# GpSimd's loop over expert blocks, nested in rounds of four, with the last waits for its scatters and gathers on ScalarE

## The chip, the core and the metric

One core of one Trainium2 chip runs the whole program. The metric is device time in microseconds, the median of three runs. A profiled execution gives the trace; its span is the time from the first to the last instruction on the core.

## What is computed

Three stages in float32, one after the other: an attention over a local window of 16 and over summaries of blocks of 32 keys, a dense layer with the maximum of three products, and a mixture of eight experts that picks one expert for each token that computes at all. The last stage is the one in which the change lies:

```python
skip_score = x @ w_skip
do_compute = skip_score > 0
out = x.copy()
...
xc = x[do_compute]
logits = xc @ w_gate
e_idx = np.argmax(logits, axis=1)
...
for e in range(E):
    mask = e_idx == e
    ...
    h = np.maximum(xc[mask] @ w1[e], 0.0)
    y[mask] = gate_w[mask, None] * (h @ w2[e])
out[do_compute] = xc + y
```

There are 1536 tokens of 512 numbers, and each expert has two matrices of 512 x 1024.

## The kernel before, in words

Each engine has its own program, written out by hand in one function of the block, and the programs meet at semaphores. The attention is done in 24 steps, and the dense layer in groups of 256 tokens between them. Rows of the dense layer's result are stored twice by SyncE's queue: into the output, and into a scratch array `x_rows`.

For the experts, the tokens are sorted into blocks of 128 that share an expert. Three blocks (EB = 3) of the expert with most tokens are written out ahead. The rest is a loop: their number `total` is known only on the chip, so PE, ACT (ScalarE), DVE (VectorE) and POOL (GpSimd) each load it into a register (`total_blocks`, line 382) and run a loop over MAXB = 19 blocks with an If inside that passes over the blocks from `total` on. The loops have lines 887 and 888 on PE, 1072 and 1073 on ACT, 1593 and 1594 on DVE, 1708 and 1709 on POOL.

For one block POOL does three things. `result_stored` (lines 1685 to 1687) waits until the scatter of the block before has landed and allows DVE to overwrite `index_now` (semaphore `result_left`). `gather_next` (lines 1669 to 1672, with `gather` from 1662) waits until the rows of the next block have been used and issues an indirect DMA for the block after it, `x_rows` to `rows`. `scatter` (lines 1678 to 1683) waits for DVE's sum of line 1376 and issues an indirect DMA, `result` to the output. Both DMAs go through POOL's own queue. An indirect DMA adds 16 to its semaphore when it has landed, `gathered` or `scattered`.

After its loop POOL waits for all scatters (line 1713), adds one to `result_left` (1714; no engine waits for that one), and waits for all gathers (1716). Then the block ends, on every engine, with a DRAIN and a barrier that POOL collects and releases; the trace puts these instructions down to line 74. The other engines have nothing between their loops and that end.

Of the kernel before, what the change touches and what calls it, by code (L numbers as in the profile page):

```python
# [51 lines left out]
ECH = 8  # L52
ECOLS = 1024
MAXB = NT + NE - 1
NB = MAXB + 2
SCALE = 1.0 / 8.0
AHEAD = 1
EB = 3
# [14 lines left out]
def program(nc, dram, out):  # L73
    with ExitStack() as ctx:
        def sem(name):
            return ctx.enter_context(nc.semaphore(name))
# [7 lines left out]
        def place(name, shape, dt=F32, region="top"):  # L84
            n = 2 if dt == BF16 else 4
            for s in shape[1:]:
                n *= s
            t = nc.alloc_sbuf_tensor_at(name, shape, dt, offset=at[region])
            at[region] += (n + 63) // 64 * 64
            return t  # L90
# [69 lines left out]
        iota_p = place("iota_p", [P, P])  # L160
        iota_b = place("iota_b", [P, NB])
        iota_e = place("iota_e", [P, NE])
# [59 lines left out]
        first = place("first", [P, NT], F32, "tables")  # L222
# [29 lines left out]
        row_hot = place("row_hot", [P, NT, P], BF16, "tables")  # L252
        blk_hot = place("blk_hot", [P, NT, NB], F32, "tables")
        places = place("places", [P, NT, 2, NB], BF16, "tables")
        gates_at = place("gates_at", [P, NT, GPARTS, NB], BF16, "tables")
        found = place("found", [P, 2, NB], F32, "tables")
        gates_found = place("gates_found", [P, GPARTS, NB], F32, "tables")
        token = place("token", [P, NB], F32, "tables")
# [19 lines left out]
        def part_of(chunk, which, a=0, n=ECOLS):  # L278

            return chunk[:, a:a + SET + n][:, bass.ds(which, n)]  # L280

        def set_of(number):

            return (number + 1) % 2 * SET
# [80 lines left out]
        index_moved, gathered = sem("index_moved"), sem("gathered")  # L365
# [5 lines left out]
        index_kept, scattered = sem("index_kept"), sem("scattered")  # L371
        gather_begun, scatter_begun, result_left = sem("gather_begun"), sem("scatter_begun"), sem("result_left")
# [3 lines left out]
        def entry(eng, n, column, top):  # L376


            return eng.value_load(table[0:1, bass.ds(n, 1), column:column + 1], min_val=0, max_val=top)

        def total_blocks(eng):
            return eng.value_load(totals[0:1, 0:1], min_val=0, max_val=MAXB)

# [170 lines left out]
        def _(pe):  # L554
# [331 lines left out]
            total = total_blocks(pe)  # L886
            with pe.Fori(0, MAXB) as n:
                with pe.If(n < total):
# [18 lines left out]
        def _(act):  # L907
# [89 lines left out]
            def rows_hi(b):  # L997
                act.wait_ge(rows_turned, b + 1)
                act.copy(r_hi[:], ps_rows_t[:]).then_inc(r_hi_done, 1)

            def up_hi(b, half):
                act.wait_ge(up_turned, 2 * b + half + 1)
                act.copy(u_hi[:, half * KD:(half + 1) * KD, :], ps_up_t[half][:]).then_inc(u_hi_done, 1)  # L1003

            def relu(b, half):
                act.wait_ge(up_done, AHEAD + 2 * b + half + 1)
                act.activation(up[:, half * 512:(half + 1) * 512], ps_up[half][:], ACT.Relu).then_inc(relu_done, 1)  # L1007
# [5 lines left out]
            def expert_hi(number, chunks):  # L1013

                for c in chunks:
                    act.wait_ge(e_raw_in[c], 16 * (number + 2))
                    act.copy(part_of(e_parts[0][c], set_of(number + 1)), part_of(e_raw[c], set_of(number + 1))
                             ).then_inc(e_hi_done, 1)
# [52 lines left out]
            total = total_blocks(act)  # L1071
            with act.Fori(0, MAXB) as n:
                with act.If(n < total):
                    ends = entry(act, n, 0, 1)
                    alone = entry(act, n, 2, 1)
                    nears = entry(act, n, 3, 1)
                    na = entry(act, n, 1, NE - 1)
                    relu(EB + n, 0)
                    up_hi(EB + n, 0)
                    relu(EB + n, 1)  # L1080
                    with act.If(alone > 0):
                        expert_hi(na, range(4))
                    with act.If(ends > 0):
                        expert_hi(na, range(4, 5))
                    up_hi(EB + n, 1)
                    rows_hi(EB + n + 1)
                    with act.If(ends > 0):
                        expert_hi(na, range(5, ECH))
                    with act.If(nears > 0):
                        expert_hi(na, range(4))  # L1090


        @block.vector
        def _(dve):
# [497 lines left out]
            total = total_blocks(dve)  # L1592
            with dve.Fori(0, MAXB) as n:
                with dve.If(n < total):
# [23 lines left out]
        def _(pool):  # L1618
# [43 lines left out]
            def gather(b, tokens=T):  # L1662
                pool.wait_ge(index_moved, b + 1)
                pool.sem_inc(gather_begun, 1)
                pool.indirect_dma_start(rows[:], None, x_rows[0:tokens, :],  # L1665
                                        bass.IndirectOffsetOnAxis(ap=index_next[:, 0:1], axis=0),
                                        bounds_check=tokens - 1, oob_is_err=False).then_inc(gathered, 16)

            def gather_next(b, tokens=T):
                pool.wait_ge(rows_turned, b)  # L1670
                pool.wait_ge(rows_kept, b)
                gather(b, tokens)
# [5 lines left out]
            def scatter(b):  # L1678
                pool.wait_ge(result_done, AHEAD + b + 1)
                pool.sem_inc(scatter_begun, 1)  # L1680
                pool.indirect_dma_start(  # L1681
                    out, bass.IndirectOffsetOnAxis(ap=index_now[:, 0:1], axis=0), result[:], None,
                    bounds_check=T - 1, oob_is_err=False).then_inc(scattered, 16)

            def result_stored(b):
                pool.wait_ge(scattered, 16 * b)
                pool.sem_inc(result_left, 1)
# [17 lines left out]
                    scatter(b)  # L1705
            pool.wait_ge(tables_done, 1)
            total = total_blocks(pool)
            with pool.Fori(0, MAXB) as n:
                with pool.If(n < total):
                    result_stored(EB + n)  # L1710
                    gather_next(EB + n + 2)
                    scatter(EB + n)
            pool.wait_ge(scattered, 16 * (total + EB))
            pool.sem_inc(result_left, 1)

            pool.wait_ge(gathered, 16 * (total + EB + 2))


# [65 lines left out]
```

## Time and profile before

| | us |
|---|---|
| runs | 481.23, 480.56, 481.12 (median 481.12) |
| the profiled execution | 481.13 |
| its span | 479.3 |
| PE busy | 452.5 (94%) |
| DVE busy | 223.3 (47%) |
| ACT busy | 177.3 (37%) |
| POOL busy | 74.0 (15%) |

The profile gives the busy time of each engine, a chain of waits followed back from the last instruction, and groups of instructions by line. Names with a q (POOLq, DVEq) are an engine's sequencer: moves, register sums, branches, semaphore steps and DRAIN, which are not counted as busy. Times in rows of a line are starts in us from the span's start, durations in ns.

### The profile page before, as it was taken

What the parts mean: (1) busy time and instruction counts of PE and PEld (TensorE: products, weight loads), DVE (VectorE), ACT (ScalarE), POOL (GpSimd) and SP (SyncE); (2) the same over time, 40 slices, a digit from 0 to 9 for tenths busy, and PEclk for the clock granted to TensorE, in tenths of its full rate; (3) what the DMA queues carried; (4) which work ended last, traced back from release to release, by engine and by line L of the source; (5) the groups of instructions that cost most, each with busy time, mean ns of one, the idle gap of its engine ahead of it and who ended that gap; (6) DMA issues with size and microseconds to landing.
All of it is one profiled execution on the core that took longest, in us unless ns stands there. A gap on an engine that the chain in (4) does not pass through costs nothing. (4 is left out here: it accounts for less than half of the span.)

```text
span 479.3 us, 10384 instructions
## 1 busy us (share of the span) xinstructions
PE 452.5 (94%) x3478; PEld 391.9 (82%) x3479; DVE 223.3 (47%) x563; ACT 177.3 (37%) x462; POOL 74.0 (15%) x81
## 2 busy tenths in 40 slices
PE   1789899999999999999999999999999999999992
PEld 1589889997999899889989997878777777877772
DVE  5867844454344234424323574753222222274751
ACT  2785533443334333333322542222222222354540
POOL 0300732220000000100000000212111111111111
PEclk9999999999999999999999999999999999999998
DMA  8998132510300030020014612192110111116300
GB/s 268 326 303 263 52 107 61 202 48 28 116 29 29 29 116 29 30 104 1 1 44 154 244 53 81 31 370 69 36 38 32 40 44 44 39 44 249 142 0 2
DMA packets 20674, 46.70 MB, mean 97 GB/s; under 512 B 3756, under 2 KB 7468, under 8 KB 20640
## 3 DMA queue, kind: packets, MB, share of 16 engines
q1 hardware_dynamic: 18240, 39.99, 24.9%
q0 software_dynamic: 2400, 6.24, 4.0%
q8 instruction: 23, 0.38, 0.3%
q14 instruction: 11, 0.09, 0.1%
HBM read 37.89 MB, written 9.96 MB: 100 GB/s over the span
## 5 line engine op out<-in xcount | busy, mean ns | idle before, releaser
L668 PE MATMUL bank<-x_hi,w_hi 128*128 128x256 f32 x432 | 127.4, 295 | 2.8 <-DVE w_lo L1151 1.9
L668 PE MATMUL bank<-x_hi,w_lo 128*128 128x256 f32 x432 | 122.1, 283 | 0.0
L668 PE MATMUL bank<-x_lo,w_hi 128*128 128x256 f32 x432 | 122.1, 283 | 0.0
L668 PEld LDWEIGHTS bank<-x_hi,w_hi 128*128 128x128 f32 x432 | 82.4, 191 | 7.2 <-DVE w_lo L1151 2.5
L668 PEld LDWEIGHTS bank<-x_lo,w_hi 128*128 128x128 f32 x432 | 82.6, 191 | 0.0
L668 PEld LDWEIGHTS bank<-x_hi,w_lo 128*128 128x128 f32 x432 | 82.5, 191 | 0.0
L1622 POOL TENSOR_TENSOR probs<-probs,rowinv 128x480 f32<-128x480 f32 x24 | 23.7, 986 | 189.7 <-DVE rowinv L1136 189.7
L1354 DVE TENSOR_TENSOR u_lo<-bank,u_hi 128x512 fp32r<-128x512 f32 x28 | 19.4, 691 | 65.8 <-ACT u_hi L1003 65.8
L971 ACT COPY h_a<-bank 128x256 f32<-128x256 f32 x36 | 13.4, 373 | 85.4 <-PE bank L668 85.4
L1007 ACT ACTIVATE up<-bank 128x512 f32<-128x512 f32 x28 | 16.8, 599 | 76.2 <-PE bank L785 57.7
L1665 POOL DMA_INDIRECT rows<-x_rows,index_next x16 | 16.6, 1039 | 177.4 <-DVE index_next L1359 120.9
L912 ACT ACTIVATE probs<-probs,negmax 128x120 f32<-128x120 f32 x96 | 36.7, 386 | 17.5 <-DVE negmax L1129 17.5
L795 PE MATMUL pair<-e_hi,u_hi 128*128 x88 | 36.4, 414 | 0.2
L785 PE MATMUL bank<-e_hi,r_hi 128*128 x88 | 35.5, 403 | 0.1
L785 PE MATMUL bank<-e_lo,r_hi 128*128 x88 | 35.4, 402 | 0.0
L1184 DVE TENSOR_TENSOR h_m<-h_a,bank 128x256 f32<-128x256 f32 x36 | 15.1, 420 | 42.7 <-PE bank L668 40.7
L795 PE MATMUL pair<-e_hi,u_lo 128*128 x88 | 34.6, 393 | 0.0
L795 PE MATMUL pair<-e_lo,u_hi 128*128 x88 | 34.4, 391 | 0.0
L785 PE MATMUL bank<-e_hi,r_lo 128*128 x88 | 34.3, 390 | 0.0
L683 PE MATMUL bank<-w_hi,h_hi 128*128 128x512 f32 x72 | 29.3, 407 | 0.0
L683 PE MATMUL bank<-w_lo,h_hi 128*128 128x512 f32 x72 | 28.1, 391 | 0.0
L683 PE MATMUL bank<-w_hi,h_lo 128*128 128x512 f32 x72 | 28.1, 391 | 0.0
(240 smaller groups left out, 789.9 us busy)
## 6 DMA issues: line engine op xcount, KB each, us to landing
e_raw<-experts_dram SPq DMA_DIRECT2D x24, 512.0 KB, 7.7
w_raw<-ffn_w_dram SPq DMA_DIRECT2D x7, 768.0 KB, 13.6
v_w<-v_dram SPq DMA_DIRECT2D x24, 192.0 KB, 3.3
k_all<-k_all_dram SPq DMA_DIRECT2D x8, 400.0 KB, 4.8
q_t<-q_dram SPq DMA_DIRECT2D x24, 128.0 KB, 4.2
x_rows<-y_rows SPq DMA_DIRECT2D x12, 256.0 KB, 2.8
out_dram<-y_rows SPq DMA_DIRECT2D x12, 256.0 KB, 3.3
v_nat<-v_nat_dram SPq DMA_DIRECT2D x3, 512.0 KB, 8.0
```

The lines of the kernel that those rows point to most:

```text
L668: mm = pe.matmul(ring_of(gr, n)[:, 0:GT], w_parts[a][:, f, (w * KD + k) * P:(w * KD + k + 1) * P], x_parts[c][:, gr % XS, k, :], start=i = ...
L683: mm = pe.matmul(ring_of(gr, UPS + t), h_parts[a][:, k, t * P:(t + 1) * P], w_parts[c][:, KF + k // 3, k % 3 * DM:(k % 3 + 1) * DM], start ...
L785: mm = pe.matmul(ps_up[half][:], (r_hi, r_lo)[a][:, k, :], part_of(e_parts[c][k], set_of(na), half * 512, 512), start=i == 0, stop=i == 3 ...
L795: mm = pe.matmul(ps_down[:], (u_hi, u_lo)[a][:, f, :], part_of(e_parts[c][KD + f // 2], set_of(na), f % 2 * DM, DM), start=(f == 0 and a + ...
L912: last = act.activation(probs[r][:, i, :], probs[r][:, i, :], ACT.Exp, bias=negmax[:, r, i:i + 1], accum_out=rowsum[:, r, i:i + 1])
L971: act.copy(h_a[:], ring_of(gr, n)[:, 0:GT]).then_inc(h_a_done, 1)
L1007: act.activation(up[:, half * 512:(half + 1) * 512], ps_up[half][:], ACT.Relu).then_inc(relu_done, 1)
L1184: dve.tensor_tensor(h_m[f % 2][:], h_a[:], ring_of(gr, n)[:, 0:GT], ALU.max).then_inc(h_ab_done, 1)
L1354: dve.tensor_tensor(at_, ps_up_t[half][:], hi, ALU.subtract).then_inc(u_lo_done, 1)
L1622: pool.tensor_tensor(probs[r][:], probs[r][:], rowinv[:, r, :].unsqueeze(2).to_broadcast([P, QUAD, KC]), ALU.mult).then_inc(normed, 1)
L1665: pool.indirect_dma_start(rows[:], None, x_rows[0:tokens, :], bass.IndirectOffsetOnAxis(ap=index_next[:, 0:1], axis=0), bounds_check=token ...
```

## The change

POOL's loop over 19 blocks becomes a loop over rounds of four blocks, with an If on the round's first block, and in it a loop over the four with the old If. The two waits and the increment behind POOL's loop move to the end of ACT's program.

```diff
+ROUND = 4
...
                     with act.If(nears > 0):
                         expert_hi(na, range(4))
+            act.wait_ge(scattered, 16 * (total + EB))
+            act.wait_ge(gathered, 16 * (total + EB + 2))
+            act.sem_inc(result_left, 1)
...
             pool.wait_ge(tables_done, 1)
             total = total_blocks(pool)
-            with pool.Fori(0, MAXB) as n:
-                with pool.If(n < total):
-                    result_stored(EB + n)
-                    gather_next(EB + n + 2)
-                    scatter(EB + n)
-            pool.wait_ge(scattered, 16 * (total + EB))
-            pool.sem_inc(result_left, 1)
-
-            pool.wait_ge(gathered, 16 * (total + EB + 2))
+            with pool.Fori(0, MAXB, ROUND) as first:
+                with pool.If(first < total):
+                    with pool.Fori(0, ROUND) as i:
+                        n = pool.snap(first + i, min_val=0, max_val=MAXB + ROUND)
+                        with pool.If(n < total):
+                            result_stored(EB + n)
+                            gather_next(EB + n + 2)
+                            scatter(EB + n)
```

The loop's head and its first wait on POOL, before. REGISTER_ALU is a register sum, ISA a sequencer step that has no name of its own here; line 1709 is the If, 1686 the wait for the scatter before:

```order
L1708 UNCONDITIONAL_BRANCH
L1709 COMPARE_AND_BRANCH
L1686 ISA
L1670 REGISTER_ALU [waits scattered]
L1663 REGISTER_ALU [waits rows_kept,rows_turned]
```

The same on POOL after the change, where 1712 is the outer loop, 1713 its If, 1714 the inner loop, 1716 the old If, and 1690 the wait for the scatter before:

```order
L1712 UNCONDITIONAL_BRANCH
L1713 COMPARE_AND_BRANCH
L1714 UNCONDITIONAL_BRANCH
L1714 ISA
L1716 COMPARE_AND_BRANCH
L1690 ISA
```

The inner loop has one ISA more than the old one, and a round puts an If and a loop around it.

From the scatter to the end of POOL's program, before. Line 1681 is the scatter, 1708 the loop, 1713 and 1716 the last waits, 74 the end of the block:

```order
L1681 DMA out_dram<-result,index_now 1536x512 [waits result_done]
L1709 UNCONDITIONAL_BRANCH
L1708 REGISTER_ALU
L1708 COMPARE_AND_BRANCH
L1713 ISA
L1716 ISA [waits scattered]
L74 UNCONDITIONAL_BRANCH [waits gathered]
```

And after (1685 is the scatter, 75 the end of the block):

```order
L1685 DMA out_dram<-result,index_now 1536x512 [waits result_done]
L1716 UNCONDITIONAL_BRANCH
L1714 REGISTER_ALU
L1714 COMPARE_AND_BRANCH
L1713 UNCONDITIONAL_BRANCH
L1712 REGISTER_ALU
L1712 COMPARE_AND_BRANCH
L75 UNCONDITIONAL_BRANCH
```

The waits for `scattered` and `gathered` have left POOL's end, and a second loop's sum and branch stand in it. They have come to the end of ACT's program, behind its loop (1073):

```order
L1090 UNCONDITIONAL_BRANCH
L1073 REGISTER_ALU
L1073 COMPARE_AND_BRANCH
L1092 ISA
L1093 ISA [waits scattered]
L75 UNCONDITIONAL_BRANCH [waits gathered]
```

There ACT's program had only the branch of line 74 before. PE, DVE and SyncE have the same instructions in the same order.

## Rows read from the trace of the kernel before

**Rows 1.** The page's head: the span, then busy time by engine.

```profile
span 479.3 us, 10384 instructions
...
PE 452.5 (94%) x3478; PEld 391.9 (82%) x3479; DVE 223.3 (47%) x563; ACT 177.3 (37%) x462; POOL 74.0 (15%) x81
```

**Rows 2.** The chain that ended last, from 455 on: start, us, what.

```profile
471.03 0.76 DVE result L1376
...
472.72 0.99 POOL out_dram L1681
```

**Rows 3.** Line 1681, whole span: count, ns min/median/max, first and last start.

```profile
L1681 POOL DMA_INDIRECT out_dram<-result,index_now x14: 997/1022/1940, 309.8 to 472.7; - x14
...
DMA to landing us min/median/max: 2.2/2.8/7.7
```

**Rows 4.** Lines 1708 and 1709 on POOL's sequencer, from 472.5 on.

```profile
L1708 POOLq COMPARE_BRANCH  x9: 40/45/45, 472.5 to 476.1; - x9
L1708 POOLq MOVE  x8: 29/29/34, 472.7 to 475.8; - x8
L1708 POOLq ALU_OP  x8: 32/32/32, 472.9 to 476.0; - x8
...
L1709 POOLq COMPARE_BRANCH  x8: 50/50/50, 472.7 to 475.9; - x8
```

**Rows 5.** Lines 1713, 1714 and 1716, behind POOL's loop.

```profile
L1713 POOLq FUSED_REGOPS  x1: 37/37/37, 476.1 to 476.1; - x1
...
L1714 POOLq EVENT_SEMAPHORE  x1: 17/17/17, 476.2 to 476.2; - x1
...
L1716 POOLq FUSED_REGOPS  x1: 37/37/37, 476.3 to 476.3; - x1
```

**Rows 6.** Line 74, the end of the block, from 470 on.

```profile
L74 POOLq EVENT_SEMAPHORE  x2: 17/17/17, 479.1 to 479.2; - x2
L74 ACTq DRAIN  x1: 8/8/8, 472.0 to 472.0; - x1
L74 PEldq DRAIN  x1: 8/8/8, 474.8 to 474.8; - x1
L74 DVEq DRAIN  x1: 17/17/17, 475.9 to 475.9; - x1
L74 POOLq COMPARE_BRANCH  x1: 38/38/38, 476.4 to 476.4; - x1
L74 POOLq DRAIN  x1: 2523/2523/2523, 476.5 to 476.5; - x1
```

**Rows 7.** Line 1681 from 465 on, its landing; POOL's last gather in the timeline.

```profile
DMA to landing us min/median/max: 2.3/2.3/2.3
...
470.64 1.02 POOL L1665 DMA_INDIRECT rows<-x_rows,index_next  x1 [9.43 <-DVE index_next L1359]
```

**Rows 8.** The loops of ACT (from 462) and DVE (from 471), empty iterations.

```profile
L1072 ACTq COMPARE_BRANCH  x9: 40/45/45, 468.4 to 471.9; - x9
...
L1593 DVEq MOVE  x8: 36/36/36, 471.7 to 475.4; - x8
```

**Rows 9.** Lines 1686, 1687 and 1671 from 450 on: the waits inside the loop.

```profile
L1686 POOLq FUSED_REGOPS  x1: 37/37/37, 460.2 to 460.2; - x1
...
L1687 POOLq EVENT_SEMAPHORE  x2: 17/17/17, 450.1 to 462.3; - x2
...
L1671 POOLq EVENT_SEMAPHORE  x2: 17/17/17, 456.7 to 469.7; - x2
```

**Rows 10.** Line 1775, the program's start, on POOL.

```profile
L1775 POOLq DRAIN  x1: 188/188/188, 0.3 to 0.3; - x1
...
L1775 POOL MEMSET const-uint8-127<- x1: 118/118/118, 0.3 to 0.3; 128x1 uint8 x1
```

**Rows 11.** Timeline of POOL, 320 to 325: start, us, what, idle before.

```profile
321.76 1.00 POOL L1681 DMA_INDIRECT out_dram<-result,index_now  x1 [10.02 <-DVE index_next L1359]
323.06 1.05 POOL L1665 DMA_INDIRECT rows<-x_rows,index_next  x1 [0.30 <-issue]
```

## Prediction

> **What bounds the kernel now.** I read the page's busy shares first. TensorE is busy for 94% of the span [rows 1], so through nearly the whole program a change on GpSimd can only move the time if TensorE comes to wait for GpSimd. Next I read the chain of waits over the last 25 us: TensorE's matmuls, the DVE addition of line 1376, then GpSimd's last scatter of line 1681 [rows 2]. The chain breaks off there: the scatter's record begins at 472.72 and takes 0.99 us, while the span is 479.3 [rows 1]. The last 5.6 us have no busy engine. They are sequencer work, which the busy shares don't count, and they have to be read line by line.
>
> Read that way, the end runs as follows. GpSimd's loop over MAXB = 19 blocks has 11 to do here: 14 scatters in all [rows 3], 3 of them ahead of the loop. After the eleventh, the sequencer still steps through eight empty iterations. Each is a MOVE, a COMPARE_BRANCH (line 1709, the If), an ALU_OP and a COMPARE_BRANCH (line 1708, the loop); their eight MOVEs start from 472.7 to 475.8 [rows 4]. So one costs (475.8 - 472.7)/7 = 0.443 us, and eight cost 3.54 us. Then come the two waits, at 476.1 and 476.3, with the semaphore step of line 1714 at 476.2 between them [rows 5]; the branch out of the block at 476.4; and GpSimd's DRAIN at 476.5, which takes 2523 ns [rows 6]. That is until 479.0, and the closing barrier follows at once (GpSimd's semaphore events at 479.1 and 479.2, end of the span 479.3).
>
> Two comparisons show that GpSimd's sequencer alone sets this end. The other engines reach their own DRAINs at 472.0 (ScalarE), 474.8 (TensorE) and 475.9 (DVE), each 8 to 17 ns long [rows 6]. And the last scatter, issued at 472.7, lands 2.3 us later, at 475.0 [rows 7], which is 1.1 us before the wait for it is reached at 476.1 [rows 5]. That wait stops nobody.
>
> **The change part by part.**
>
> *The empty iterations.* With 11 blocks the rounds that begin at 0, 4 and 8 run; the round at 8 has one empty inner iteration (n = 11); the rounds at 12 and 16 are skipped whole. So after the last scatter there is one empty inner iteration, a return to the outer loop and two empty rounds. The inner one holds the same four instructions as before and one more, the sum first + i, which the order shows as ISA. I price that at 0.08 us, the step from line 1713's FUSED_REGOPS to line 1714, a form of the same kind [rows 5]. The exit from the inner loop and the outer loop's ALU_OP and COMPARE_BRANCH I take at 0.13 us, since the last ALU_OP, COMPARE_BRANCH and the instruction after the loop stand at 476.0, 476.1 and 476.1 [rows 4, 5]. The bounds, nothing and one whole empty iteration of 0.443 us, move the sum by at most 0.31 us. Two skipped rounds have the four instructions of an empty iteration, 0.443 us each. In all 0.443 + 0.08 + 0.13 + 2 x 0.443 = 1.54 us in place of 3.54: **2.00 us less**. The unconditional branches that the order lists at loop heads and at the ends of an If have no record in the trace of before (line 1708 and line 1709 show MOVE, ALU_OP and COMPARE_BRANCH alone [rows 4]), so I count them as nothing.
>
> *The last waits leave GpSimd.* Lines 1713, 1714 and 1716 go from its path. They start at 476.1 and the branch that follows them at 476.4 [rows 5, 6], three steps of 0.08 us: **0.25 us less**. The branch to DRAIN, 0.1 us, stays.
>
> So GpSimd enters its DRAIN at 476.5 - 2.25 = 474.25, say **474.3**, 0.7 us before the last scatter lands at 475.0, where before it entered 1.5 us after.
>
> *The waits on ScalarE.* ScalarE leaves its loop with all its empty iterations done by 471.9 [rows 8] and is now held until the scatter lands, 475.0, then passes the second wait (for the last gather, which was issued at 470.6, 2.1 us before the scatter [rows 7]), the increment and the branch: three steps of 0.08 and a branch of 0.1, so its DRAIN comes at about 475.4. Nothing is queued behind these waits on ScalarE; only the barrier waits for it, and DVE's DRAIN at 475.9 is later. Cost: nothing, with DVE's empty iterations, which run until 475.4 and beyond [rows 8], as cover. Without that cover ScalarE would still have to pass the end of GpSimd's DRAIN, over 1 us later.
>
> *What the rounds add inside the loop.* Each of 11 blocks gets one more step of 0.08 us, and each of 3 rounds its own MOVE, test and loop exit, at most one empty iteration, 0.443 us. Both lie at the head of an iteration, between a scatter's issue and the wait for that scatter. Of that wait the trace shows: line 1686 begins at 460.2, line 1687 ends it at 462.3 [rows 9], so 2.1 us in which GpSimd has nothing to do; and the following gather is held by other engines until 469.7 (line 1671 [rows 9]). At most 0.6 us in a stretch of 2.1, with 7 us behind it: nothing. If that cover went (a scatter that lands at once), the 7 us ahead of the gather would still hide it. Neither DVE, PE nor SP has another instruction.
>
> *What DRAIN does, then,* is the one unknown. The trace of before shows GpSimd's DRAIN twice: 188 ns at the program's start, beside short memsets [rows 10], and 2523 ns at the end, after indirect DMAs. Bounds: its length could fall to the 0.19 us of the first, or its end could stay where it is, 479.0, which from 474.3 is 4.7 us, or come later still (rival C). I take 2.52 us: that row has the same place in the program and the same work ahead of it, and it began when no engine had been busy for 2.8 us (473.7 to 476.5) and the last scatter had landed, so the trace names nothing that it could have been waiting for.
>
> **Sum.** The profiled execution took 481.13 us, its span 479.3 and 1.83 us around it that the change leaves alone; the median of the runs, 481.12, is the same. Less 2.00 and 0.25: **478.9 us**. DRAIN would run from 474.3 to 476.8, still the last thing before the barrier, 0.9 us behind DVE's. A change under 0.2%, 0.96 us, can't be told from none.
>
> **The rivals.**
>
> *A, DRAIN counts from the landing.* If its 2.5 us are a closing of the DMA queue that can begin only when the last scatter has landed, it ends at 475.0 + 2.5 = 477.5 in place of 479.0: 1.5 us less, **479.6 us**. For it: only now would DRAIN begin with a DMA open, and no row of before shows such a case. Against it: DRAIN's 2.5 us then hold no wait for the DMA and still follow it, for which no row gives a reason. Chance 0.14.
>
> *B, DRAIN ends at a fixed moment.* If DRAIN has no length of its own and waits for something on GpSimd that the records leave out and that ends at 479.0 however early the sequencer arrives, then the empty iterations were hidden behind it, and the change does nothing: **481.1 us**. For it: at the start DRAIN plainly is such a wait, since it begins at 0.3 beside a memset of 118 ns and lasts 188 ns [rows 10]. Against it: whatever it were would last 5.3 us beyond the scatter's record, which ends at 473.7; yet earlier a gather's record begins at 323.06, 0.3 us after that of a scatter (321.76 + 1.00), and takes 1.05 us [rows 11]. Chance 0.16. The Trainium skill has this as its rule, in "PSUM — Partial Sum Buffer", section "Engine vs sequencer instructions": a drain waits until its engine is fully idle. The 188 ns at the start agree; the 2523 ns, 2.8 us after the last engine record, don't by what the records show. By the rule the sum would be no gain, by the row as taken 2.25 us.
>
> *C, slower: DRAIN entered with a DMA open.* If DRAIN, arriving 0.7 us ahead of the scatter's landing, disturbs that DMA or goes another way, it lengthens. The largest disturbance that a scatter shows is the slowest landing, 7.7 us beside a median of 2.8 [rows 3]: 4.9 us more, and the time would be 478.9 + 4.9 = **483.8 us**. It decides from a DRAIN of 4.7 us on; below that the change is still a gain. For it: both engines' closing steps now overlap a DMA. Against it: in the loop GpSimd's sequencer runs on beside an open scatter in every block (line 1708's MOVE at 472.7 [rows 4] stands beside the scatter's record), and those steps are no longer beside it than the later ones, 29 to 34 ns. Chance 0.08.
>
> *D, more is gained.* If DRAIN shrinks to well below 2.5 us because its length was tied to the waits ahead of it, DVE's DRAIN at 475.9 becomes the last, the barrier follows in 0.3 us (479.0 to 479.3), the span is 476.2 and the time **478.0 us**. For it: the 188 ns at the start; against it: the length after indirect DMAs is the only one that fits the place. Chance 0.06.
>
> **How the numbers follow.** The forecast, DRAIN of unchanged length, has 0.56; its own range is 478.4 to 479.3 (0.31 us for the price of the loop's exit, and the spread of the runs of before, 480.56 to 481.23). Forecast and A hold 0.70, so the range must reach B as well: 478.4 to 481.2 leaves out C and D, 0.14. Faster by over 0.2% are the forecast, A and D: 0.76. Within 0.2% is B: 0.16. Slower is C: 0.08.
>
> **What would show it right or wrong.** In the profile after: three MOVEs of the loops in place of eight behind the last scatter; GpSimd's DRAIN at 474.2 to 474.4; its length 2.5 us (forecast), 3.2 (A), 4.7 (B), over 4.7 (C), under 1.6 (D); ScalarE's DRAIN at about 475.4; DVE's and TensorE's where they were. The prediction is wrong if DRAIN's end doesn't move with its start, or if an engine other than GpSimd reaches the barrier last.

## The result, and the profile after

The changed kernel takes 478.69 us (median of 20 runs, 477.73 to 480.56), the one before 481.09 (20 runs): a ratio of 0.995, 95% interval [0.994, 0.9959], so 2.4 us less. The forecast was 478.9. The ratios here and further on leave out two far slower runs, one of 509.39 us of the kernel before and one of 2479.85 us among the experiments.

The page's head after, beside [rows 1]:

```profile
span 476.3 us, 10378 instructions
...
PE 451.9 (95%) x3478; PEld 391.4 (82%) x3479; DVE 223.1 (47%) x563; ACT 177.1 (37%) x462; POOL 74.0 (16%) x81
```

Nothing that an engine does has changed; the span is 3.0 us shorter. To see how much of that belongs to the change, start from the last work that both kernels do alike, DVE's last addition and the scatter that follows it. The last lines of the timelines of DVE and POOL, after (start, us, engine, line, what, idle before), and the landing of that scatter, counted from its start:

```profile
470.51 0.75 DVE L1380 SCALAR_TENSOR_TENSOR result<-pair,gate_now,rows_keep 128x512 f32<-128x512 f32 x1 [1.20 <-PE pair L796]
...
472.17 1.02 POOL L1685 DMA_INDIRECT out_dram<-result,index_now  x1 [1.01 <-DVE result L1380]
...
DMA to landing us min/median/max: 2.3/2.3/2.3
```

Before, the addition began at 471.03 [rows 2]. The scatter began at 472.69 by the timeline, 0.03 us ahead of what the chain in [rows 2] gives:

```profile
472.69 1.02 POOL L1681 DMA_INDIRECT out_dram<-result,index_now  x1 [1.03 <-DVE result L1376]
```

So 0.5 us of the 3.0 came about earlier in the program. That is the spread of single executions, not the change: in those shown further on whose TensorE has the same program, the addition begins anywhere from 470.2 to 472.0. From the addition to the end of the span there were 8.27 us before (479.3 - 471.03) and 5.82 after: 2.45 us less, beside 2.40 in the medians.

POOL's sequencer behind the last scatter, after, lines 1712 (outer loop) and 1714 (inner loop) from 471 on: count, ns min/median/max, first and last start. Beside it [rows 4] had eight MOVEs:

```profile
L1712 POOLq ALU_OP  x3: 32/32/32, 472.5 to 473.4; - x3
L1712 POOLq COMPARE_BRANCH  x3: 40/45/53, 472.6 to 473.5; - x3
L1712 POOLq MOVE  x2: 34/34/34, 472.8 to 473.2; - x2
...
L1714 POOLq ALU_OP  x2: 32/32/32, 471.9 to 472.4; - x2
L1714 POOLq COMPARE_BRANCH  x2: 48/53/58, 472.0 to 472.5; - x2
L1714 POOLq FUSED_REGOPS  x1: 38/38/38, 472.2 to 472.2; - x1
```

The two MOVEs of line 1712 are the two skipped rounds, the one FUSED_REGOPS of line 1714 is the empty inner iteration; the sum first + i stands in place of the MOVE, not beside it. The end of the block, where [rows 6] had POOL's DRAIN at 476.5:

```profile
L75 POOLq EVENT_SEMAPHORE  x2: 17/17/17, 476.1 to 476.2; - x2
L75 POOLq DRAIN  x1: 2527/2527/2527, 473.6 to 473.6; - x1
L75 PEldq DRAIN  x1: 8/8/8, 474.3 to 474.3; - x1
L75 ACTq DRAIN  x1: 8/8/8, 474.6 to 474.6; - x1
L75 DVEq DRAIN  x1: 17/17/17, 475.3 to 475.3; - x1
```

DRAIN now begins 1.41 us after the start of the scatter's record, where it was 3.86, and is as long as before. It begins 0.9 us ahead of that scatter's landing (472.17 + 2.27 = 474.44) and pays nothing for it. ScalarE, which now waits for the landing, is ready at 474.6.

### The profile page after: what moved, and what is told of

It reads as the page before. It is cut to its first block and busy times, and to the rows that moved or that the text cites. A ratio compares the mean times of both kernels' runs of the same rounds, so it can differ in the third digit from the quotient of the medians.

```text
span 476.3 us, 10378 instructions
## 1 busy us (share of the span) xinstructions
PE 451.9 (95%) x3478; PEld 391.4 (82%) x3479; DVE 223.1 (47%) x563; ACT 177.1 (37%) x462; POOL 74.0 (16%) x81
## 5 line engine op out<-in xcount | busy, mean ns | idle before, releaser
L669 PEld LDWEIGHTS bank<-x_hi,w_lo 128*128 128x128 f32 x432 | 82.5, 191 | 0.0
```

The source lines that it names most:

```text
L669: mm = pe.matmul(ring_of(gr, n)[:, 0:GT], w_parts[a][:, f, (w * KD + k) * P:(w * KD + k + 1) * P], x_parts[c][:, gr % XS, k, :], start=i = ...
```

## The experiments

Times are set beside runs of the kernel before on the same chip. Because the profiled executions differ ahead of the end, ends are compared from the start of DVE's last addition to the end of the span: 8.27 us before, 5.82 after.

**The two parts, each alone.** The waits on ScalarE, with the flat loop on POOL:

```diff
-            with pool.Fori(0, MAXB, ROUND) as first:
...
+            with pool.Fori(0, MAXB) as n:
+                with pool.If(n < total):
+                    result_stored(EB + n)
+                    gather_next(EB + n + 2)
+                    scatter(EB + n)
```

> GpSimd's loop is flat again, over 19 blocks with eight empty iterations, and only the last waits stay on ScalarE. Theory (DRAIN takes 2.52 us from the moment that GpSimd's sequencer reaches it): DRAIN's start, counted from the start of the last scatter's record, falls from 3.86 us (before) to about 3.45, by the three steps and the branch; its length stays at 2.52; the time falls by 0.4 us, to 480.7. Rival (the waits were what held DRAIN's end, and the rounds add little): most of the 2.4 us, a time below 479.5.

Measured: 481.21 us beside 481.08, ratio 1.0004 [0.9995, 1.0013]. The end of the profiled execution does what was expected: DRAIN at 475.6 with the scatter's record at 472.14, that is 3.45 us after it, 2523 ns long, and the end 7.86 us after the addition, 0.4 less than before.

```profile
472.14 1.02 POOL L1685 DMA_INDIRECT out_dram<-result,index_now  x1 [1.02 <-DVE result L1380]
...
L75 POOLq DRAIN  x1: 2523/2523/2523, 475.6 to 475.6; - x1
```

The median of the runs doesn't show these 0.4 us. The interval's low end is 0.24 us under the kernel before, so what was expected lies just outside it; why, the runs don't say. The rival, most of the gain, is out.

The rounds, with the last waits back on POOL:

```diff
-            act.wait_ge(scattered, 16 * (total + EB))
-            act.wait_ge(gathered, 16 * (total + EB + 2))
-            act.sem_inc(result_left, 1)
...
+            pool.wait_ge(scattered, 16 * (total + EB))
+            pool.sem_inc(result_left, 1)
+
+            pool.wait_ge(gathered, 16 * (total + EB + 2))
```

> The loop in rounds of four, and the last waits back on GpSimd, behind the loop. Theory: the sequencer reaches the wait for the last scatter 1.4 us after the start of its record, so the wait now really waits for the landing, 2.3 us after it; DRAIN follows about 0.3 us later, 2.6 us after the start of the record, and lasts 2.52; the time falls by 1.2 us, to 479.9. With the 0.4 us of the other part alone that makes 1.6 of 2.4: the rest comes only with both. Rival (the two parts add up): 2.0 us less, 479.1.

Measured: 480.0 us, ratio 0.9976 [0.9967, 0.9985], 1.1 us less; the end is 7.02 us after the addition. DRAIN begins 2.61 us after the scatter's record, held by the wait for the landing as expected:

```profile
472.55 1.02 POOL L1682 DMA_INDIRECT out_dram<-result,index_now  x1 [1.02 <-DVE result L1377]
...
L75 POOLq DRAIN  x1: 2527/2527/2527, 475.2 to 475.2; - x1
```

So the parts don't add up: 0.40 and 1.25 us at the end of the span, 2.45 together. With fewer empty iterations the wait on POOL, which had stopped nobody, becomes a real one; on ScalarE it is free.

**DRAIN later, DRAIN sooner.** Eight more empty rounds:

```diff
-            with pool.Fori(0, MAXB, ROUND) as first:
+            with pool.Fori(0, MAXB + 8 * ROUND, ROUND) as first:
```

> The changed kernel with eight more empty rounds behind the last scatter (the outer loop runs to 51 in place of 19). Theory: eight times 0.45 us later, DRAIN begins about 5.0 us after the start of the scatter's record and lasts 2.52; the time rises by 3.6 us over the changed kernel, to 482.3. Rival (DRAIN ends a fixed time after the scatter, if it is reached early enough): it shrinks, and the time rises by less than 2 us.

Measured: 482.68 us, ratio to before 1.0038 [1.0024, 1.0052], 4.0 us above the changed kernel's 478.69, where 3.6 was expected. In the profile DRAIN begins at 476.9, 4.95 us after the start of the scatter's record (471.93), takes 2527 ns, and the end moves by 3.5 us (9.36 after the addition, from 5.82):

```profile
471.93 1.02 POOL L1685 DMA_INDIRECT out_dram<-result,index_now  x1 [1.02 <-DVE result L1380]
...
L75 POOLq DRAIN  x1: 2527/2527/2527, 476.9 to 476.9; - x1
```

From 1.41 to 4.95 us after the start of that record, DRAIN's length doesn't depend on when it begins.

No empty iteration on POOL at all:

```diff
-            with pool.Fori(0, MAXB, ROUND) as first:
-                with pool.If(first < total):
...
+            with pool.If(total > 0):
+                with pool.Fori(0, total) as n:
+                    result_stored(EB + n)
+                    gather_next(EB + n + 2)
+                    scatter(EB + n)
```

> The changed kernel with GpSimd's loop run exactly as often as there are blocks (its end is the number of blocks), so that no empty iteration is left. DRAIN is reached before the scatter's record has begun to run long. Theory in its plain form (2.52 us from when the sequencer reaches it): DRAIN ends about 2.6 us after the start of the scatter's record, 1.3 us earlier than in the changed kernel; then DVE, which reaches the barrier 3.2 us after that start, is the last, and the time falls by 0.8 us, to 477.9. Rival (DRAIN first waits until GpSimd has done the scatter's descriptors, a record of 1.02 us, and then takes 2.5): it ends 3.55 us after the start, 0.4 us earlier than now: 478.3.

Measured: 478.53 us, ratio to before 0.9942 [0.9929, 0.9956]; against the changed kernel's 478.69 the runs can't tell it. The profile can:

```profile
473.64 1.02 POOL L1685 DMA_INDIRECT out_dram<-result,index_now  x1 [1.02 <-DVE result L1380]
...
L75 POOLq DRAIN  x1: 3648/3648/3648, 473.6 to 473.6; - x1
L75 PEldq DRAIN  x1: 8/8/8, 475.8 to 475.8; - x1
L75 ACTq DRAIN  x1: 8/8/8, 476.1 to 476.1; - x1
L75 DVEq DRAIN  x1: 17/17/17, 476.8 to 476.8; - x1
```

Here DRAIN begins 0.1 us ahead of the scatter's record. It is longer, 3648 ns, and ends 2.5 us after the scatter's record does (473.64 + 1.02 = 474.66). The rival is right and the plain theory falls: DRAIN first waits until the scatter's record has ended, and its 2.5 us come after that. The end is 5.43 us after the addition, 0.39 less than in the changed kernel, where the rival had 0.4.

All four loops exact:

```diff
-            with pe.Fori(0, MAXB) as n:
-                with pe.If(n < total):
+            with pe.If(total > 0):
+                with pe.Fori(0, total) as n:
...
-            with act.Fori(0, MAXB) as n:
-                with act.If(n < total):
+            with act.If(total > 0):
+                with act.Fori(0, total) as n:
...
-            with dve.Fori(0, MAXB) as n:
-                with dve.If(n < total):
+            with dve.If(total > 0):
+                with dve.Fori(0, total) as n:
```

> As the one with GpSimd's exact loop, and TensorE, ScalarE and DVE also run their loops exactly as often as there are blocks. Theory: DVE no longer steps through eight empty iterations of 0.53 us after its last addition and reaches the barrier before GpSimd has scattered; only GpSimd's DRAIN and ScalarE's wait for the landing (2.5 us after the start of the scatter's record) are left. If DRAIN takes 2.52 us from when it is reached, the time is about 0.5 us under that of the kernel with GpSimd's exact loop alone; if it waits for the scatter's record first, it is the same as that one, since GpSimd is the last in both.

Measured: **476.02 us**, ratio to before 0.9884 [0.9865, 0.9903], 5.3 us less than before. The end is 5.44 us after the addition, the same as with POOL's exact loop alone, as the second reading of DRAIN had it. The other 2.5 us were expected by neither: the addition itself comes sooner. The row of all 14 additions, before and then with the exact loops (first and last start):

```profile
L1376 DVE SCALAR_TENSOR_TENSOR result<-pair,gate_now,rows_keep x14: 751/751/754, 308.1 to 471.0; 128x512 f32<-128x512 f32 x14
```

```profile
L1380 DVE SCALAR_TENSOR_TENSOR result<-pair,gate_now,rows_keep x14: 750/751/752, 308.3 to 469.0; 128x512 f32<-128x512 f32 x14
```

From the first to the last it is 162.9 us and 160.7, 2.3 us less before rounding; in the changed kernel it is 163.1 (307.4 to 470.5), with POOL's exact loop alone 163.0. TensorE's granted clock in the loop was 1.00 before and with the exact loops, so the clock is not it. TensorE's timeline at the seam of two blocks shows where the time lies. Before:

```profile
444.61 0.39 PE L795 MATMUL pair<-e_lo,u_hi 128*128 x1
444.83 0.39 PE L795 MATMUL pair<-e_hi,u_lo 128*128 x1
445.19 0.49 PE L785 MATMUL bank<-e_hi,r_hi 128*128 x1
445.52 0.40 PE L785 MATMUL bank<-e_lo,r_hi 128*128 x1
445.75 0.39 PE L785 MATMUL bank<-e_hi,r_lo 128*128 x1
```

With the exact loops:

```profile
442.99 0.39 PE L796 MATMUL pair<-e_lo,u_hi 128*128 x1
443.22 0.39 PE L796 MATMUL pair<-e_hi,u_lo 128*128 x1
443.44 0.39 PE L786 MATMUL bank<-e_hi,r_hi 128*128 x1
443.68 0.40 PE L786 MATMUL bank<-e_lo,r_hi 128*128 x1
443.91 0.39 PE L786 MATMUL bank<-e_hi,r_lo 128*128 x1
```

Matmuls start 0.23 us apart; at the seam of before the next two steps are 0.36 and 0.33, so 0.23 us is lost there. PE's sequencer has two steps more at this seam: the loop's MOVE (line 887) and the If's branch (888). Before, and then with the exact loops, from the loop's closing branch to the load of the block's entry in the table (379 and 380):

```profile
L887 PEldq COMPARE_BRANCH  x1: 221/221/221, 443.2 to 443.2; - x1
L887 PEldq MOVE  x1: 37/37/37, 443.5 to 443.5; - x1
...
L888 PEldq COMPARE_BRANCH  x1: 83/83/83, 443.6 to 443.6; - x1
...
L379 PEldq TENSOR_LOAD <-table x1: 306/306/306, 444.1 to 444.1; - x1
```

```profile
L889 PEldq COMPARE_BRANCH  x1: 207/207/207, 441.6 to 441.6; - x1
L889 PEldq FUSED_REGOPS  x1: 68/68/68, 441.9 to 441.9; - x1
...
L380 PEldq TENSOR_LOAD <-table x1: 300/300/300, 442.2 to 442.2; - x1
```

From branch to load it is 0.83 us before (443.25 to 444.07) and 0.60 with the exact loops (441.62 to 442.22): the same 0.23 us. The matmuls of the next block come that much later; ten times over it is 2.3 us, by which the additions moved together. PE's loop wasn't changed alone: that it is PE's and not ScalarE's or DVE's rests on these rows.

**Where DRAIN's 2.5 us come from.** Three small programs that leave out the whole computation: they clear the output, and POOL does no indirect DMA, one, or twelve.

> A small program alone: DVE clears a tile, SyncE stores it to all rows of the output, GpSimd waits for that and ends without a DMA of its own. Everything else of the computation is left out. Theory (the 2.5 us come from indirect DMAs having gone through GpSimd's queue): GpSimd's last DRAIN is short, 0.2 us or less. Rival (it is the price of the last DRAIN on GpSimd whatever it did): 2.5 us.

> The same small program, with one indirect scatter on GpSimd and a wait for its landing before the end. Theory: one DMA through GpSimd's queue is enough, DRAIN takes 2.5 us though the scatter has landed. Rival (DRAIN's length grows with the DMAs that went before, 30 in the full kernel): about 0.1 to 0.3 us.

> The same with twelve indirect scatters, one after the other, each waited for. Theory (a fixed price): 2.5 us again, as with one. Rival (it grows with their number): about 1 us with twelve against 2.5 with the full kernel's 30.

The last DRAIN of the three, one row each, with none, one and twelve:

```profile
L70 POOLq DRAIN  x1: 41/41/41, 11.2 to 11.2; - x1
```

```profile
L70 POOLq DRAIN  x1: 132/132/132, 15.0 to 15.0; - x1
```

```profile
L70 POOLq DRAIN  x1: 1040/1040/1040, 53.6 to 53.6; - x1
```

The theory of one fixed price fell. From one to twelve DMAs DRAIN grows by 908 ns, 82.5 each, and 30 of them, the 16 gathers and 14 scatters of the full kernel, would make 132 + 29 x 82.5 = 2525 ns: measured 2523 and 2527. So DRAIN has about 50 ns and 82.5 ns for each indirect DMA that went through POOL's queue, though in the small programs all had landed (the last of the twelve 0.17 us before DRAIN began). Two more small programs ask what is counted, the rows or the DMAs, and whether an earlier DRAIN takes off what it has counted:

```diff
-                pool.indirect_dma_start(out, bass.IndirectOffsetOnAxis(ap=index[:, 0:1], axis=0), rows[:], None,
+                pool.indirect_dma_start(out, bass.IndirectOffsetOnAxis(ap=index[0:16, 0:1], axis=0), rows[0:16, :], None,
```

> The small program with twelve scatters of 16 rows each in place of 128. If DRAIN's length goes with the number of DMAs: 1040 ns again. If it goes with the rows (or descriptors) that they moved: an eighth of the part that grows, about 50 + 124 = 170 ns.

```diff
                 pool.wait_ge(scattered, 16 * i)
+                if i == 11:
+                    pool.drain()
```

> The small program with twelve scatters, and a DRAIN ahead of the twelfth. New theory: the DRAIN in the middle takes about 50 + 11 x 82.5 = 960 ns, the last one 132 ns, as after one scatter. Rival (nothing is taken off): the last one takes 1040 ns.

With 16 rows a scatter the last DRAIN is 1040 ns again: DMAs are counted, not rows. With a DRAIN ahead of the twelfth scatter, the one in the middle takes 962 ns and the last 129. The last DRAIN with 16 rows, and then both with the one in the middle:

```profile
L70 POOLq DRAIN  x1: 1040/1040/1040, 46.9 to 46.9; - x1
```

```profile
L103 POOLq DRAIN  x1: 962/962/962, 49.8 to 49.8; - x1
...
L70 POOLq DRAIN  x1: 129/129/129, 54.5 to 54.5; - x1
```

**Paying DRAIN where POOL is idle.** One line in POOL's loop, in the changed kernel and in the one with four exact loops:

```diff
                             result_stored(EB + n)
+                            pool.drain()
                             gather_next(EB + n + 2)
```

> The changed kernel with one more instruction in GpSimd's inner loop: a DRAIN between the wait for the last scatter and the next gather, where GpSimd has 7 us to spare. The new theory (DRAIN's length is 50 ns and 82.5 ns for each indirect DMA that went through GpSimd's queue since the one before: 41, 132, 1040 and 2523 ns after 0, 1, 12 and 30): the last DRAIN has two of them to account for and takes about 0.2 us; DVE, which reaches the barrier 4.8 us after its last addition starts, becomes the last, and the time falls by 0.7 us against the changed kernel, to 478.0. Rival (the length goes with all DMAs of the execution and an earlier DRAIN takes nothing off): 2.5 us and the time of the changed kernel, 478.7.

Measured: 477.71 us, ratio to before 0.993 [0.9917, 0.9944]; the end is 5.07 us after the addition, 0.75 less, with DVE's DRAIN at 475.0 the last to arrive. The line's DRAINs in the loop, and then the last one:

```profile
L1718 POOLq DRAIN  x11: 213/213/731, 335.7 to 461.5; - x11
...
L75 POOLq DRAIN  x1: 985/985/985, 473.3 to 473.3; - x1
```

Inside the loop they are as the new theory has them: 50 + 2 x 82.5 = 215 ns for a block's two DMAs, and 731 for the first, which finds eight (710 by the theory). The last one was to take 0.2 us and took 985 ns. It begins at 473.25 and ends at 474.24, 0.12 us after the scatter's landing (471.84 + 2.27 = 474.11), as if a short DRAIN waited for the landing. In the changed kernel that can't be seen, because its DRAIN of 2.5 us ends 1.7 us after the landing.

> The kernel with all four loops exact, and the same DRAIN in GpSimd's loop. By the new theory GpSimd reaches the barrier about 1.2 us after the start of the last scatter's record, and ScalarE, which waits for that scatter's landing (2.3 us after the start), is the last: 1.1 us less than with the exact loops alone, 474.9. By the rival nothing changes: 476.0.

Measured: **475.72 us**, ratio to before 0.9893 [0.9875, 0.991]. In its profile the end is 4.35 us after the addition, 1.1 less than with the exact loops alone, as the new theory had it. DRAIN is not done 1.2 us after the start of the scatter's record, though; it takes 2482 ns from 470.37 and ends at 472.85, again 0.12 us behind the landing, and ScalarE's is only just later:

```profile
L75 POOLq DRAIN  x1: 2482/2482/2482, 470.4 to 470.4; - x1
L75 ACTq DRAIN  x1: 8/8/8, 472.9 to 472.9; - x1
```

That DRAIN waits for the landing rests on these two runs alone. In both the landing came 1.25 us after the end of the scatter's record, so a wait of fixed length behind that record would look the same; no run tells the two apart. From the first to the last addition it is 161.0 us here, 0.35 more than without DRAIN in the loop, and TensorE stood idle for 0.30 us at one wait for DVE's `u_lo` (until 436.80); one profile doesn't say whether DRAIN has a part in that. In the runs, 474.99 to 477.4 us, it can't be told from the 476.02 of the exact loops without it. Both beat the changed kernel by over 2 us.

## Why the prediction was right, point by point

- **The size.** The measured 478.69 lies in the forecast's own range, 478.4 to 479.3; the whole range, up to 481.2, would also have held no gain.
- **What bounds the end.** Right: POOL's sequencer, read by line where the busy shares and the chain show nothing. Taking steps from it took time from the whole.
- **Steps taken away, 2.00 + 0.25 us.** Measured 2.45 from the scatter's record to DRAIN. The 0.2 too little is the sum of small terms. The steps behind the scatter took 1.41 us after (472.17 to 473.58), not 1.54, mostly since the sum first + i replaces a MOVE and isn't added to it. The branch ahead of DRAIN, which I left standing at 0.1 us and which took 0.15, has no record after; it had carried the wait for the gathers. Against these, the eight empty iterations had taken 3.47 us, not 3.54, because the last one doesn't go round again.
- **The waits on ScalarE cost nothing.** Right: it is ready 0.2 us after the landing, not 0.4, and 0.7 us ahead of DVE. The two parts need each other: with the waits on POOL the rounds give 1.25 of the 2.45 us, and the waits moved without the rounds give 0.40.
- **The rounds cost nothing inside the loop.** Right: from the first to the last addition it is 163.1 us after and 162.9 before, and the wait that was named as cover is still there, line 1690 at 459.7 to line 1691 at 461.8:

```profile
L1690 POOLq FUSED_REGOPS  x1: 37/37/37, 459.7 to 459.7; - x1
...
L1691 POOLq EVENT_SEMAPHORE  x1: 17/17/17, 461.8 to 461.8; - x1
```

- **DRAIN of 2.52 us, from when it is reached.** Right in size (2527 ns), and it decided the sum; the argument behind it was thin, "the same place in the program and the same work ahead of it". What the runs put in its place: 82.5 ns for each of 30 DMAs, beginning no sooner than the end of POOL's last record, and, in the two runs with a short DRAIN, an end no sooner than the last landing. Ahead of it POOL had been done for 2.8 us before, and for 0.4 us after (record's end 473.2, DRAIN 473.6); a change that had gone 0.4 us further would have met the first limit, as the exact loop did. No term of the prediction stands for that limit, so it is luck that this change stayed clear of it.
- **Rival A** (from the landing, 479.6) is out, since DRAIN ran through the landing; what may be true of it is the lower limit that the short DRAINs showed. **Rival B** (a fixed moment) is out by the profile after, and by the eight more rounds once more. The rule of the Trainium skill that it was set beside ("PSUM — Partial Sum Buffer", section "Engine vs sequencer instructions": a drain waits until the engine is idle) holds in the runs with exact loops, where DRAIN outlasts the scatter's record (3648 ns, the record 1.02 us). The 82.5 ns for each DMA come on top of that wait. **Rival C** (a DRAIN that an open DMA lengthens) didn't come: 2527 ns with the DMA open, 2523 without; a short DRAIN did get longer beside an open DMA, 985 ns in place of 0.2 us. **Rival D** didn't come in this kernel, but came with a DRAIN in the loop, where DVE arrives last.

## What to carry to other kernels

The end of a program is read on the sequencers, line by line: empty iterations of a loop, waits and DRAIN don't count as busy, and the engine that reaches the barrier last pays for all of them. A wait that stops nobody can become a real one when the steps ahead of it go, so move both together, and put the wait on an engine that has time. An If inside a loop also costs at its head on the engine that bounds the kernel (here 0.23 us a block), and a loop that runs exactly as often as there is work needs none.

## What the runs showed of the hardware that was not expected

- DRAIN on POOL took 41 ns with no indirect DMA behind it and about 82.5 ns more for each one (132 after one, 1040 after twelve, 2523 to 2527 after 30), whether of 128 rows or 16. It was as long with the last of the 30 open as with all landed. An earlier DRAIN takes its share off, and one for each block in the changed kernel's loop cost nothing there (162.9 us from the first to the last addition, 163.1 without), since POOL waits anyway.
- With an If within TensorE's loop TensorE lost 0.23 us at each block, and its sequencer's two steps more at the loop's head account for it (0.83 us from branch to load in place of 0.60). Over ten blocks that was worth as much as the whole change that was forecast.
- The runs of one kernel spread by 2.8 us (the changed one, 477.73 to 480.56) and up to 3.6 (the one with eight more rounds, 481.47 to 485.08), and profiled executions of the same TensorE program reach the last addition up to 1.8 us apart; a part of 0.4 us was plain at the end of the profile and not in the median.
